# Layer 1's rounded gate: a second ScalarE pass over the bank instead of a VectorE copy

### What does this kernel compute?

```python
def _moe_ref(x, w_in, w_out):          # x: 2304 x 512, w_in: 512 x 2048, w_out: 2048 x 512
    h = x @ w_in
    sp = np.where(h > 20.0, h, np.log1p(np.exp(np.minimum(h, 20.0))))
    g = h * np.tanh(sp)
    return g @ w_out

x = attention(q, k, v)                 # softmax within chunks of 64
x = _moe_ref(x, moe_w_in, moe_w_out)   # layer 1
return _moe2_ref(x, moe2_w_in, moe2_w_out)   # layer 2, another gate
```

### Which lines change?

The copy `round_g` on VectorE is taken out. ScalarE runs the gate function a second time over the same bank and writes `g_hi`; ahead of that pass it waits until the second product that read the buffer last is done. `g_made` is counted after the second pass, and VectorE's subtraction waits for it.

```diff
-                act.activation(h_sb[:, b, :], h_ps[:, b, 0:TOK], ACT.Mish).then_inc(g_made, 1)
+                act.activation(h_sb[:, b, :], h_ps[:, b, 0:TOK], ACT.Mish)
+                if c >= 2:
+                    act.wait_ge(g_used, c - 1)
+                act.activation(g_hi[:, b, :], h_ps[:, b, 0:TOK], ACT.Mish).then_inc(g_made, 1)
...
-            def round_g(T, s):
-
-                c, b = CHUNKS * T + s, s % 2
-                dve.wait_ge(g_made, c + 1)
-                if not (isinstance(c, int) and c < 2):
-                    dve.wait_ge(g_used, c - 1)
-                dve.tensor_copy(g_hi[:, b, :], h_sb[:, b, :]).then_inc(g_hi_made, 1)
-
...
                 c, b = CHUNKS * T + s, s % 2
-                dve.wait_ge(g_hi_made, c + 1)
+                dve.wait_ge(g_made, c + 1)
+                if c >= 2:
+                    dve.wait_ge(g_used, c - 1)
                 dve.tensor_tensor(g_lo[:, b, :], h_sb[:, b, :], g_hi[:, b, :].bitcast(F32),
                                   ALU.subtract).then_inc(g_split, 1)
...
                     if s > 0 or not first:
-                        round_g(*((T, s - 1) if s > 0 else (T - 1, CHUNKS - 1)))
                         rest_of_g(*((T, s - 1) if s > 0 else (T - 1, CHUNKS - 1)))
...
-            round_g(TILES - 1, CHUNKS - 1)
             rest_of_g(TILES - 1, CHUNKS - 1)
```

More of the change, by code:

```diff
@@ L243, in attention_then_two_ffns @@
         g_made = sem("g_made")
-        g_hi_made = sem("g_hi_made")
         g_split = sem("g_split")
```

### Where does the old version spend its time?

One profiled execution on the slowest core, in us unless ns is written; L12 is line 12 of the kernel. 1 busy time (PEld: TensorE's weight loads), 2 busy tenths in 40 slices (PEclk: granted clock), 3 DMA queues, 4 the chain that ended last, 5 costly groups with the idle time before them and its releaser, 6 DMA issues.

```text
span 800.1 us, 14636 instructions
## 1 busy us (share of the span) xinstructions
PE 792.3 (99%) x6094; PEld 784.0 (98%) x6094; DVE 549.4 (69%) x929; ACT 321.5 (40%) x432; POOL 0.7 (0%) x6
## 2 busy tenths in 40 slices
PE   8999999999999999999999999999999999999998
PEld 7999999999999999999999999999999999999998
DVE  6888566546755664664455668778787998777773
ACT  6555132313313231321334446446778543333331
POOL 0000000000000000000000000000000000000000
PEclk9999999999999999999999999999999999999999
DMA  8553243233525423353132242342876455444421
GB/s 286 170 176 117 78 152 139 87 112 133 174 91 164 137 89 112 115 188 152 54 133 91 99 178 114 118 184 99 301 246 214 141 181 171 133 132 132 133 81 53
DMA packets 74659, 113.16 MB, mean 141 GB/s; under 512 B 6240, under 2 KB 47712, under 8 KB 74592
## 3 DMA queue, kind: packets, MB, share of 16 engines
q1 hardware_dynamic: 74160, 111.44, 41.4%
q10 hardware_dynamic: 432, 0.79, 0.3%
HBM read 69.21 MB, written 42.99 MB: 140 GB/s over the span
## 4 chain that ended last, share of the span: by engine, by line
PE 94%; DVE 3%; DMA 2%; ACT 1%; issue 0%; ACTq 0%; SPq 0%; DVEq 0%
PE ps L633 9%; PE ps L635 8%; PE ps L634 8%; PE ps L616 8%; PE ps L614 8%; PE ps L615 8%; PE ps L754 7%; PE ps L756 7%; PE ps L755 7%; PE ps L667 7%; PE ps L670 7%; PE ps L669 7%; PE ps L575 1%; PE ps L543 1%; DMA raw<-scratch 1%; DMA raw<-k_blocks 1%
## 5 line engine op out<-in xcount | busy, mean ns | idle before, releaser
L903 ACT ACTIVATE raw<-ps 128x384 f32<-128x384 f32 x96 | 47.2, 492 | 260.3 <-PE ps L616 260.3
L633 PE MATMUL ps<-xg_hi,w_hi 128*128 128x384 f32 x384 | 130.2, 339 | 0.0
L634 PE MATMUL ps<-xg_lo,w_hi 128*128 128x384 f32 x384 | 128.3, 334 | 0.0
L635 PE MATMUL ps<-xg_hi,w_lo 128*128 128x384 f32 x384 | 128.3, 334 | 0.0
L616 PE MATMUL ps<-xg_hi,w_lo 128*128 128x384 f32 x380 | 127.0, 334 | 0.0
L614 PE MATMUL ps<-xg_hi,w_hi 128*128 128x384 f32 x380 | 126.9, 334 | 0.0
L615 PE MATMUL ps<-xg_lo,w_hi 128*128 128x384 f32 x380 | 126.9, 334 | 0.0
L754 PE MATMUL ps<-w_hi,xg_hi 128*128 128x256 f32 x334 | 94.7, 284 | 0.5 <-DVE xg_lo L1308 0.2
L755 PE MATMUL ps<-w_lo,xg_hi 128*128 128x256 f32 x334 | 94.5, 283 | 0.0
L756 PE MATMUL ps<-w_hi,xg_lo 128*128 128x256 f32 x334 | 94.5, 283 | 0.0
L1175 DVE CAST xg_hi<-raw 128x384 fp32r<-128x384 f32 x96 | 34.3, 357 | 77.0 <-PE ps L635 76.7
(11 more groups left out here) (110 smaller groups left out, 1521.6 us busy)
## 6 DMA issues: line engine op xcount, KB each, us to landing
g_scratch<-raw SPq DMA_DIRECT2D x48, 384.0 KB, 2.5
raw<-g_scratch SPq DMA_DIRECT2D x144, 128.0 KB, 2.5
sums<-raw SPq DMA_DIRECT2D x16, 896.0 KB, 5.0
raw<-sums SPq DMA_DIRECT2D x16, 896.0 KB, 4.9
raw<-w_in SPq DMA_DIRECT2D x24, 256.0 KB, 3.6
raw<-w_out SPq DMA_DIRECT2D x24, 256.0 KB, 4.7
raw<-q_blocks SPq DMA_DIRECT2D x18, 256.0 KB, 4.9
raw<-v_blocks SPq DMA_DIRECT2D x18, 256.0 KB, 3.0
```

Source lines behind the costliest of these rows:

```text
L633: pe.matmul(bank, wh, gh, start=(s == 0), stop=False)
L634: pe.matmul(bank, wh, gl, start=False, stop=False)
L635: mm = pe.matmul(bank, wl, gh, start=False, stop=(s == CHUNKS - 1))
```

### What were the times without the change?

| | |
|---|---|
| median of three runs | 801.54 us (801.46 to 801.56) |
| the profiled execution's own time | 801.87 us |
| its span in the profile | 800.1 us |
| TensorE busy | 792.3 us, 99% |
| VectorE busy | 549.4 us, 69% |
| ScalarE busy | 321.5 us, 40% |
| VectorE copy into `g_hi`, 96 times | 34.3 us, mean 357 ns |
| ScalarE gate, 96 times | 47.2 us, mean 492 ns |
| granted TensorE clock, mean | 0.999 |
| matmuls of layer 1, start to start | 0.17 us, so 2.07 us for the 12 of a product |

### What was expected?

The prediction took TensorE, busy 99% of the span, to bound the kernel. It summed 801.5 + 1.2 + 1.2 + 1.0 = 804.9 us, less small start gains, to 804.7 us, range 802.6 to 806.4.

### What happened to the run time?

Run time stayed within half a per cent, up by 0.33%.

The kernel takes 804.17 us (median of 7 runs, 803.73 to 804.46) after the change, and 801.54 us (7 runs, 800.83 to 802.17) before it: a ratio of 1.0033, 95% interval 1.0024 to 1.0043. It is slower by about 2.6 us.

What follows compares the result with a forecast made beforehand.

Steps and rivals of the forecast that it cites:

- The long run of layer 1: Most of layer 1: banks and low parts are needed two or more 2.07 us products after the second pass; no loss expected.
- Chunk 5 of the first tile: First tile, layer 1: the second pass's wait delays attention rounding and the gate's low part; TensorE waits about 1.2 us.
- Chunk 9: First tile, layer 1: same order of work as chunk 5, so TensorE was put to wait another 1.2 us.
- The hand-over: Layer 1 to layer 2: last second pass shifts ScalarE 2.15 us, idle time absorbs half; first group's products lose about 1.0 us.
- Small gains at the start: Start of the kernel: where VectorE was late, small gains take off a little, from the sum 804.9 to 804.7 us.
- The way to not slower: First tile: lighter VectorE hides both waits, leaving only the hand-over's 1.0, 802.5 us; chance of within 0.2% was 0.15.

### Why was the prediction right?

The main cause: the change moves a wait for TensorE from VectorE's queue into ScalarE's, ahead of the second pass, and in three chunks other work that TensorE soon needs stands behind it there. That makes the kernel 2.6 us slower (804.17 against 801.54 us). The wait alone, put into the kernel before without any second pass, took 804.5 us; the second pass alone, without that wait, took 800.95 us; the changed kernel with the pass moved behind the other work in those three chunks took 800.8 us, against 801.22 us for the kernel before, measured beside these three.

That ScalarE, VectorE and GpSimd work their queues strictly in order is what the Trainium skill (PSUM — Partial Sum Buffer, Engine vs sequencer instructions) states as well. The trace agrees for ScalarE: at chunk 5 it idles 2.69 us ahead of the second pass, and the rounding of an attention block, whose inputs were there more than 2 us before the pass started (37.80 against 40.11 us), follows 0.39 us behind the start of the pass.

Point by point:

- **The long run of layer 1 costs nothing.** Right. TensorE is busy for all of the 265 us from 100 to 365 us, though ScalarE's busy time there rises from 74 to 101 us. From the gate of chunk 13 to that of chunk 95 it takes 357.55 us before and after: both passes with the subtraction end before TensorE asks for the bank or the low part.
- **Chunk 5 of the first tile: about 1.2 us.** Right in mechanism and near in size: the starts of TensorE's matmuls lose 1.30 us. The chain ran as told, from the block's rounding over the softmax maximum, the exponential and the rounding of weights to the low part of the weights on VectorE, with the gate's low part behind it. With 0.84 us added, by which the first gate is earlier in the trace after, the rounding, the maximum and the low part of the weights start at 41.34, 41.95 and 46.43 us; the forecast had 41.35, 41.95 and 46.4. The forecast's 1.2 us lies between the idle time in the trace, 1.02 us, and that loss, which has the slower step behind the wait in it too.
- **Chunk 9: another 1.2 us, by likeness.** Right, 1.30 us again, though the forecast worked out no times for it and didn't ask what the first wait would do to it. The first wait shifted TensorE and so the start of the second chain alike, so the one didn't hide the other.
- **The hand-over: about 1.0 us.** A little high: 0.86 us in the trace. Layer 2's first copy that seeds a bank starts 2.16 us later by the clock of the trace after than by that of the trace before, and the gate of chunk 95 was already 1.30 us late by the same clocks. (These 1.30 us are not the loss at one chunk: they are the 2.60 us of both chunks, less the gain at the start and the 0.84 us of the earlier first gate.) The shift of ScalarE's queue was put at 2.15 us from VectorE's old copy; in the trace it is 2.08 us once those 1.30 us are taken off (435.30 against 431.92 us), and consecutive instructions overlap by 0.1 us where there was idle time before.
- **Small gains at the start.** Right in kind, too small in size: the forecast took off 0.2 us (804.9 to 804.7) without rows for it, and it is about 0.5 us. The kernel with the pass moved in three chunks is 0.56 us shorter than the kernel before from the first gate to layer 2, since VectorE, without its copy, is no longer late at chunks 1, 6 and 10.
- **The way to not slower, a lighter VectorE that hides both waits.** It didn't come: VectorE was lighter, but it was waiting for ScalarE (2.17 us at chunk 5), and a faster engine gains nothing while it waits.

The sum by the trace is 1.30 + 1.30 + 0.86 - 0.5 = 3.0 us, 0.5 us being what chunks 1, 6 and 10 give back. The medians differ by 2.6 us, with an interval of 1.9 to 3.4 us; the forecast was 3.2 us. So the total is as near as it is partly by luck: the two waits were put 0.1 us too low each, the hand-over 0.14 us too high and the gain 0.3 us too low, and these offset each other in part.

### What carries over to other kernels?

When work moves from one engine to another, move the waits with it in your mind: list what stands behind the new wait in the receiving engine's queue, and see which of that work the bottleneck asks for next. The engine's busy share doesn't tell (ScalarE rose to 45% and had room), and a steady state with room to spare doesn't either: look at the odd chunks, those with extra work and the hand-over. If such a wait is needed, put the instruction that carries it behind the work that doesn't need it: moving three calls took this kernel from 804.17 to 800.80 us.

### What did the runs show of the hardware that was not expected?

- A wait of TensorE costs more than its idle time says. Behind each wait the first matmul has 0.44 us instead of 0.33 us in the trace, and the next one starts after 0.28 us instead of 0.17 us. An idle time of 1.02 us was 1.30 us lost, by the starts: idle time counts from the end of the matmul ahead, 0.17 us after the next one would have started, and the late start of the one behind adds 0.11 us.
- Short waits leave no idle time at all in the trace, since pipelined matmuls overlap. The three of the kernel before, at chunks 1, 6 and 10, are about 0.5 us together; only the distance from start to start shows them.
- A second read of each bank by ScalarE, 96 times, with no new wait for TensorE, cost nothing that could be measured: a ratio of 0.9998, interval 0.9989 to 1.0007.
